# First-stage weights scaled by ScalarE into PSUM and split from there, and another order of the opening

### Which function is being tuned?

```python
batch, n_heads, seq, head_dim = (4, 8, 768, 48)   # 3072 tokens, d_model 384, d_ff 1536 and 2048
k_n = k / (np.linalg.norm(k, axis=-1, keepdims=True) + 1e-06)
for t in range(S):
    y[:, :, t] = np.einsum('bhd,bhde->bhe', q[:, :, t], state)
    v_old = np.einsum('bhde,bhd->bhe', state, kt)
    state = state + bt[:, :, :, None] * np.einsum('bhd,bhe->bhde', kt, vt - v_old)

rms = np.sqrt(np.mean(x * x, axis=-1, keepdims=True) + 1e-06)
xn = x / rms * rms_g
g = xn @ w_gate
x = (g * (1.0 / (1.0 + np.exp(-g))) * (xn @ w_val) @ w_out)

h = x @ w_in
sp = np.where(h > 20.0, h, np.log1p(np.exp(np.minimum(h, 20.0))))
out = h * np.tanh(sp) @ w_out
```

### Which lines change?

ScalarE now writes the scaled fp32 third into one of two PSUM banks (those that the gate and value products use later), waits for that write, and casts the high part from the bank; VectorE subtracts the high part from the bank. The stage buffer is free after ScalarE's first write, and the first MLP waits once for all 27 thirds. In the opening ScalarE loads its table first; VectorE clears fewer columns, and only the query tile, the powers and one small tile before it lets the others go; the diagonals and the masks come later (settle), and the second unit's keys are loaded behind the first unit's queries. GpSimd's first query subtraction waits for the first normalized keys.

```diff
--- before.py
+++ after.py
@@ -280,9 +280,11 @@
 
         s_const = sem("s_const")
         s_zero = sem("s_zero")
+        s_pads = sem("s_pads")
         s_carry = sem("s_carry")
         s_ready = sem("s_ready")
         s_stage = [sem("s_stage0"), sem("s_stage1")]
+        s_wup = sem("s_wup")
         s_whi = sem("s_whi")
         s_wlo = sem("s_wlo")
         s_k = [sem("s_k0"), sem("s_k1")]
@@ -427,6 +429,9 @@
         W_SPLIT = 3
         W_CHUNKS = [("g", k) for k in range(KT)] + [("v", k) for k in range(KT)] + [("o", c) for c in range(CH)]
 
+        def w_bank(k):
+            return (psG, psV)[k % 2]
+
         def weight_parts(kind, k):
             if kind == "g":
                 return wg_hi[:, k, :], wg_lo[:, k, :]
@@ -437,6 +442,7 @@
 
         W_STEPS = [("weights", (n, i)) for n in range(len(W_CHUNKS)) for i in range(W_SPLIT)]
         SET_UP = {c: W_STEPS[(c + 3) * len(W_STEPS) // 3:(c + 4) * len(W_STEPS) // 3] for c in (-3, -2, -1)}
+        SET_UP[-3] = [("diagonal", level) for level in range(4, LEVELS + 1)] + SET_UP[-3]
         X_SPLIT = (6, 8, 10)
         W2_T = 4
         W2_CHUNKS = [("i", k) for k in range(KT)] + [("o", c) for c in range(F2 // W2_T)]
@@ -466,10 +472,12 @@
         def w2_chunk_split(n):
             return w2_split(n, (W2_SPLIT if n < KT else W2O_SPLIT) - 1)
 
-        def phase1_slots(body, lead, first_x):
+        def phase1_slots(body, lead, settle, first_x):
 
 
             for c in range(-AHEAD, UNITS + 1):
+                if c == 1 - AHEAD:
+                    settle()
                 if c == UNITS:
                     first_x()
                 slot(Unit(c), body, UNITS, SET_UP.get(c, ()), lead)
@@ -520,7 +528,7 @@
             def load_w(n):
                 kind, k = W_CHUNKS[n]
                 if n >= 2:
-                    sp.wait_ge(s_wlo, W_SPLIT * (n - 1))
+                    sp.wait_ge(s_wup, W_SPLIT * (n - 1))
                 if kind == "o":
                     src = w_out.rearrange("(c t p) n -> c p t n", t=FT, p=P)[k]
                     dst = stage[:, n % 2, :].rearrange("p (t n) -> p t n", t=FT)
@@ -533,9 +541,9 @@
             sp.dma_start(ident[:, :], consts).then_inc(s_const, 16)
             sp.dma_start(const16[:, :, :], consts16.rearrange("p (n c) -> p n c", n=2 + LEVELS)).then_inc(s_const, 16)
             sp.dma_start(g_col[:, :], rms_g).then_inc(s_const, 16)
-            load_k(Unit(1))
             sp.wait_ge(s_ready, 1)
             load_q(Unit(0))
+            load_k(Unit(1))
             load_w(0)
             load_w(1)
             load_q(Unit(1))
@@ -609,6 +617,8 @@
                     pool.wait_ge(s_prep, prep_n(u, "sum"))
                     nc.gpsimd.tensor_tensor(small[:, 1, :], small[:, 0, :], powers[:, 0, :], ALU.pow).then_inc(s_len, 1)
                 elif step == "kn":
+                    if u.c == 0:
+                        pool.wait_ge(s_prep, prep_n(u, "kn"))
                     pool.wait_ge(s_qhi, u.count(1, 1))
                     nc.gpsimd.tensor_tensor(kq_lo[:, u.tri, :, 1, :], q_raw[:, u.par, :, :], kq_hi[:, u.tri, :, 1, :], ALU.subtract).then_inc(s_qlo, 1)
 
@@ -661,11 +671,13 @@
             def nothing(step, u):
                 pass
 
+            def settle():
+                pool.wait_ge(s_const, 48)
+                pool.wait_ge(s_causal, 1)
+
             pool.wait_ge(s_ready, 1)
-            pool.wait_ge(s_const, 48)
-            pool.wait_ge(s_causal, 1)
             phase1_slots({"prep": prep, "inv": inv, "chain": nothing, "norm": norm, "xT": xT, "mlp": nothing, "x2": nothing,
-                          "weights": nothing, "weights2": nothing}, POOL_LEAD, lambda: None)
+                          "diagonal": nothing, "weights": nothing, "weights2": nothing}, POOL_LEAD, settle, lambda: None)
 
 
         @block.scalar
@@ -799,7 +811,13 @@
                 kind, k = W_CHUNKS[n]
                 hi, _ = weight_parts(kind, k)
                 scale = O_SCALE if kind == "o" else g_col[:, k:k + 1]
-                nc.scalar.activation(hi[:, cols], stage[:, n % 2, cols], ACT.Copy, scale=scale).then_inc(s_whi, 1)
+                k = n * W_SPLIT + i
+                if k >= 2:
+                    act.wait_ge(s_wlo, k - 1)
+                up = w_bank(k)
+                nc.scalar.activation(up[:, :], stage[:, n % 2, cols], ACT.Copy, scale=scale).then_inc(s_wup, 1)
+                act.wait_ge(s_wup, k + 1)
+                nc.scalar.copy(hi[:, cols], up[:, :]).then_inc(s_whi, 1)
 
             def split_x(t, k):
                 loads = t.c // 2 + 1
@@ -817,17 +835,23 @@
                 hi, _, src = weight2_parts(n, i)
                 nc.scalar.activation(hi, src, ACT.Copy, scale=W_SCALE if n < KT else O_SCALE).then_inc(s_w2hi, 1)
 
-            act.wait_ge(s_const, 48)
-            act.wait_ge(s_ready, 1)
-            nc.scalar.preload_act_table_set("silu_and_others")
-            for level in range(2, LEVELS + 1):
+            def diagonal(level, _=None):
+
                 eye, dst = ident16, Pm[:, level - 2, :, :]
                 if level <= MASKED:
                     eye, dst = columns(eye, level, 1), columns(dst, level, 1)
                 nc.scalar.copy(dst, eye.unsqueeze(1).to_broadcast(list(dst.shape))).then_inc(s_eye, 1)
-            act.wait_ge(s_causal, 1)
+
+            def settle():
+                act.wait_ge(s_const, 48)
+                for level in (2, 3):
+                    diagonal(level)
+                act.wait_ge(s_causal, 1)
+
+            nc.scalar.preload_act_table_set("silu_and_others")
+            act.wait_ge(s_ready, 1)
             phase1_slots({"prep": prep, "inv": inv, "chain": chain, "norm": norm, "xT": xT, "mlp": mlp, "x2": x2_out,
-                               "weights": weights, "weights2": weights2}, ACT_LEAD, first_x)
+                               "diagonal": diagonal, "weights": weights, "weights2": weights2}, ACT_LEAD, settle, first_x)
 
 
             nc.scalar.preload_act_table_set("mish")
@@ -999,9 +1025,7 @@
                 cols = slice(i * DFF // W_SPLIT, (i + 1) * DFF // W_SPLIT)
                 kind, k = W_CHUNKS[n]
                 hi, lo = weight_parts(kind, k)
-                scale = O_SCALE if kind == "o" else g_col[:, k:k + 1]
-                nc.vector.scalar_tensor_tensor(lo[:, cols], stage[:, n % 2, cols], scale, hi[:, cols],
-                                               ALU.mult, ALU.subtract).then_inc(s_wlo, 1)
+                nc.vector.tensor_tensor(lo[:, cols], w_bank(n * W_SPLIT + i)[:, :], hi[:, cols], ALU.subtract).then_inc(s_wlo, 1)
 
             def split_x(t, k):
                 dve.wait_ge(s_xhi, t.count(KT, k + 1))
@@ -1019,22 +1043,27 @@
                 nc.vector.scalar_tensor_tensor(lo, src, W_SCALE if n < KT else O_SCALE, hi, ALU.mult, ALU.subtract).then_inc(s_w2lo, 1)
 
 
-            for x in (kc_hi[:, :, :, :], kc_lo[:, :, :, :], kn[:, :, :], q_raw[:, :, :, :], St[:, :, :], S_hi[:, :, :], S_lo[:, :, :]):
-                nc.vector.memset(x, 0.0).then_inc(s_zero, 1)
+            def settle():
+                dve.wait_ge(s_const, 48)
+                nc.vector.tensor_scalar(causal[:, 0, :], upper, -N_SCALE / K_SCALE ** 2, None, ALU.mult)
+                nc.vector.tensor_scalar(causal[:, 1, :], upper, N_SCALE / K_SCALE ** 2, None, ALU.mult)
+                masks = const16[:, 1:1 + LEVELS, :]
+                nc.vector.tensor_scalar(masks, masks, 1.0 / N_SCALE, None, ALU.mult)
+                nc.vector.tensor_scalar(g_col[:, :], g_col[:, :], W_SCALE, None, ALU.mult).then_inc(s_causal, 1)
+                dve.wait_ge(s_causal, 1)
+
+            nc.vector.memset(q_raw[:, :, :, :], 0.0).then_inc(s_zero, 1)
             nc.vector.memset(powers[:, 0, :], 0.5).then_inc(s_zero, 1)
             nc.vector.memset(powers[:, 1, :], -0.5).then_inc(s_zero, 1)
-            dve.wait_ge(s_zero, 9)
+            dve.wait_ge(s_zero, 3)
             nc.vector.memset(small_m[:, :], 0.0).then_inc(s_ready, 1)
+            pads = (kn[:, :, D:DP], kc_hi[:, :, :, D:DP], kc_lo[:, :, :, D:DP], St[:, :, :], S_hi[:, :, :], S_lo[:, :, :])
+            for x in pads:
+                nc.vector.memset(x, 0.0).then_inc(s_pads, 1)
             dve.wait_ge(s_ready, 1)
-            dve.wait_ge(s_const, 48)
-            nc.vector.tensor_scalar(causal[:, 0, :], upper, -N_SCALE / K_SCALE ** 2, None, ALU.mult)
-            nc.vector.tensor_scalar(causal[:, 1, :], upper, N_SCALE / K_SCALE ** 2, None, ALU.mult)
-            masks = const16[:, 1:1 + LEVELS, :]
-            nc.vector.tensor_scalar(masks, masks, 1.0 / N_SCALE, None, ALU.mult)
-            nc.vector.tensor_scalar(g_col[:, :], g_col[:, :], W_SCALE, None, ALU.mult).then_inc(s_causal, 1)
-            dve.wait_ge(s_causal, 1)
+            dve.wait_ge(s_pads, len(pads))
             phase1_slots({"prep": prep, "inv": inv, "chain": chain, "norm": norm, "xT": xT, "mlp": mlp, "x2": x2_out,
-                               "weights": weights, "weights2": weights2}, DVE_LEAD, first_x)
```

(11 more changed lines are left out.)

### What did one profiled run look like?

One profiled execution on the slowest core, in us unless ns is written; L12 is line 12 of the kernel. 1 busy time (PEld: TensorE's weight loads), 2 busy tenths in 40 slices (PEclk: granted clock), 3 DMA queues, 4 the chain that ended last, 5 costly groups with the idle time before them and its releaser, 6 DMA issues.

```text
span 1151.1 us, 36400 instructions
## 1 busy us (share of the span) xinstructions
PE 1088.1 (95%) x15969; PEld 845.7 (73%) x15969; DVE 621.1 (54%) x1045; ACT 631.3 (55%) x1217; POOL 459.3 (40%) x316
## 2 busy tenths in 40 slices
PE   2567899999999999999999999999999999999998
PEld 1345899999999999999999999984444444444443
DVE  5888677777777777777777763354222221222211
ACT  4456677776766676677766666455232333333322
POOL 2667666666666666666666663000000000000000
PEclk9678999999999999999999999999999999999999
DMA  4222011111111111111111100062000101010000
GB/s 132 89 82 57 17 30 31 31 30 31 30 31 31 30 31 30 31 31 31 31 30 31 30 17 23 14 218 69 28 28 11 45 1 55 1 56 1 24 5 28
DMA packets 40332, 44.47 MB, mean 39 GB/s; under 512 B 6000, under 2 KB 34288, under 8 KB 39792
## 3 DMA queue, kind: packets, MB, share of 16 engines
q1 hardware_dynamic: 40176, 42.15, 12.2%
HBM read 32.70 MB, written 9.44 MB: 37 GB/s over the span
## 4 chain that ended last, share of the span: by engine, by line
PE 90%; DVE 3%; POOL 2%; issue 2%; ACT 2%; DMA 0%; SPq 0%; ACTq 0%; DVEq 0%; POOLq 0%
PE bank L1231 25%; PE bank L1284 16%; PE bank L1269 16%; PE bank L1244 12%; PE bank L1108 3%; PE bank L1131 3%; PE bank L1147 2%; PE bank L1145 2%; PE bank L1195 1%; PE bank L1172 1%; POOL Noff L632 1%; PE bank L1191 1%; PE bank L1202 1%; PE bank L1088 1%; DVE bank L934 1%
## 5 line engine op out<-in xcount | busy, mean ns | idle before, releaser
L632 POOL TENSOR_TENSOR Noff<-NA_hi,const 128x512 f16<-128x512 f16 (+1 forms) x144 | 267.7, 1873 | 232.8 <-ACT NA_hi L685 231.8
L1044 DVE TENSOR_TENSOR g_lo<-gg,g_hi 128x512 f16<-128x512 f32 x96 | 66.4, 692 | 258.6 <-ACT gg L842 258.5
L839 ACT ACTIVATE g_hi<-bank 128x512 f16<-128x512 f32 x96 | 57.3, 597 | 235.4 <-PE bank L1269 235.4
L1231 PE MATMUL bank<-xT_hi,wg_hi 128*128 128x128 f16 x864 | 159.4, 219 | 0.7 <-DVE xT_lo L977 0.7
L1244 PE MATMUL bank<-hid_hi,wo_hi 128*128 128x128 f16 x864 | 158.4, 219 | 1.3 <-DVE hid_lo L994 1.3
L1231 PE MATMUL bank<-xT_hi,wv_hi 128*128 128x128 f16 x864 | 156.8, 219 | 2.8 <-DVE hid_lo L994 2.8
L1231 PE MATMUL bank<-xT_lo,wg_hi 128*128 128x128 f16 x864 | 159.3, 219 | 0.0
L1231 PE MATMUL bank<-xT_hi,wg_lo 128*128 128x128 f16 x864 | 159.3, 219 | 0.0
L1244 PE MATMUL bank<-hid_lo,wo_hi 128*128 128x128 f16 x864 | 158.1, 219 | 0.0
L1244 PE MATMUL bank<-hid_hi,wo_lo 128*128 128x128 f16 x864 | 158.0, 219 | 0.0
L1231 PE MATMUL bank<-xT_lo,wv_hi 128*128 128x128 f16 x864 | 156.5, 219 | 0.0
(11 more groups left out here) (151 smaller groups left out, 3018.2 us busy)
## 6 DMA issues: line engine op xcount, KB each, us to landing
stage<-w_out SPq DMA_DIRECT2D x7, 768.0 KB, 4.8
k_raw<-k_tok SPq DMA_DIRECT2D x24, 192.0 KB, 2.4
q_raw<-q_col SPq DMA_DIRECT2D x48, 96.0 KB, 2.7
v_raw<-v_tok SPq DMA_DIRECT2D x24, 192.0 KB, 2.8
x_col<-x2T SPq DMA_DIRECT2D x24, 192.0 KB, 2.1
xt<-x_col SPq DMA_DIRECT2D x6, 768.0 KB, 4.3
out_col<-ot SPq DMA_DIRECT2D x6, 768.0 KB, 3.5
stage<-w_in SPq DMA_DIRECT2D x3, 1024.0 KB, 5.0
```

Of the source, the lines that this page charges most:

```text
L632: nc.gpsimd.tensor_tensor(Noff[:, u.par, level % 2, hs, :], NA_hi[:, u.tri, hs, 0, :], mask, ALU.mult).then_inc(s_pm, 1)
L839: nc.scalar.activation(g_hi[:, x.f % 4, :], HB[x.f % 4][:, :], ACT.Mish, scale=1.0 / W_SCALE).then_inc(s_ghi, 1)
L1044: nc.vector.tensor_tensor(g_lo[:, x.f % 4, :], gg[:, x.f % 2, :], g_hi[:, x.f % 4, :], ALU.subtract).then_inc(s_glo, 1)
L1231: mm = nc.tensor.matmul(out[:, m * P:(m + 1) * P], w[:, k, f * P:(f + 1) * P], x[:, u.par, k, :], start=(k == 0 and i == 0), stop=(k == KT ...
```

### What were the times without the change?

| what | value |
|---|---|
| median of 3 runs | 1153.55 us (1153.28 to 1154.07) |
| profiled execution, its own time | 1153.02 us |
| its span | 1151.1 us |
| TensorE busy, whole span | 1088.1 us (95%) |
| VectorE, ScalarE, GpSimd busy | 621.1, 631.3, 459.3 us |
| 150 to 700 us: TensorE busy | 549.97 of 550.00 us, granted clock 1.00 |
| 50 to 60 us: TensorE, VectorE, ScalarE, GpSimd busy | 4.23, 8.80, 7.15, 4.87 of 10 us, clock 0.84 |
| 30 to 35 us: the same | 2.46, 2.44, 1.28, 5.00 of 5 us, clock 0.50 |
| first matmul of the first MLP | 108.34 us |
| last low part of the 27 weight thirds starts | 105.1 us |

### Faster or slower?

Change in run time: -0.98%.

The changed kernel takes 1142.04 us (median of 4 runs, 1140.88 to 1142.37), beside 1153.41 us for the kernel before on the same chip: 11.4 us less, a ratio of 0.9902 with a 95% interval from 0.9888 to 0.9917.

What follows compares the result with a forecast made beforehand. TensorE, busy 549.97 of 550.00 us from 150 to 700 us, was taken as the bound, so only the first 108 us could change: 1153.55 - 7 (opening) - 4 (weights) = 1142.5 us, range 1135 to 1149.

Steps and rivals of the forecast that it cites:

- 7 off for the opening: First key work up to the first key square: its path gets shorter, counted at 7 us after allowing for possible waits.
- 4 off for the weight splits: Weight splits in the set-up: VectorE's shorter subtractions against ScalarE's extra casts, net 4 us off.
- the step to the end: First 108 us, before the first gate matmuls: what is won or lost there shifts the end one for one.
- the 10 won and 16 spent: Weight splits: at least 10 us of VectorE saved, against 16 us more of ScalarE for 27 casts.
- the table load and the six diagonal copies: Opening: table load goes under the loads and the copies behind the first key square; 5.4 us leave the path.
- keys that are there early: Opening: the keys should be there near 3.5 us, worth 1.5 us more.
- a small VectorE operation that waited for GpSimd: Opening: tensor_scalar on small took 1.12 us beside a GpSimd subtraction that now waits; about 0.9 us goes.
- queries and copies coming back: Opening: copies return on ScalarE where it has gaps, queries and first weights may be waited for; hence 7 us counted.
- VectorE's saving: 27 low-part subtractions: at least 10 us, from 28.9 us with SBUF splits to 18.4 with PSUM operands.
- ScalarE's extra casts: Set-up: 27 casts of about 0.59 us, 16 us more where ScalarE is busy about half the time.
- The rival: Set-up: in-order ScalarE becomes the bound, all 16 us on the path against 11 won, about 1158 us; slower 0.04.

### Why was the prediction right?

The prediction was 1142.5 us, 7 off for the opening and 4 off for the weight splits, passed to the end one for one; measured were 1142.04 us, 11.4 off. Both parts and the step to the end were right in kind. The agreement to 0.5 us is in part luck: the 4 was not worked out from the 10 won and 16 spent that stood behind it, and each part, taken back alone, measures somewhat more than forecast (7.2 to 7.4 and 5.4 to 5.6), taken alone about as much (6.0 and 4.2).

**The main cause.** The kernel is faster because its set-up, which TensorE must wait for, is shorter at two places that add up: the first key work no longer stands behind the table load, the diagonal copies and the clears, and VectorE's subtraction of the weights' low parts no longer collides with GpSimd's work in SBUF. With the new opening alone the kernel took 1147.63 us, 6.0 less than before; with the new splits alone 1149.44 us, 4.2 less; with both 11.4 less. Their sum, 10.2, leaves 1.2 us, which the spread of those runs (1.9 and 2.6 us from lowest to highest) covers.

**The step from the set-up to the end held.** From 150 to 700 us TensorE is busy 549.78 of 550.00 us after the change (549.97 before). The state product of the second unit, at the end of the set-up, came 11.4 us earlier (107.74 to 96.31 us), as did the end, and in the runs with one part alone the two shifts agreed to within about 1 us.

**The opening, forecast at 7 us, measured at 6.0 alone and 7.2 to 7.4 on top of the new splits.** The mechanism was right. Its three terms were 5.4 us for the table load and the six diagonal copies, 1.5 for keys that are there early, and 0.9 for a small VectorE operation that waited for GpSimd: 7.8 in sum, and the key transposes came 8.1 us earlier (15.77 to 7.65 us). With ScalarE's old order put back, the changed kernel lost 5.5 us (1147.59 us); with all of VectorE's clears put back ahead of the go, 2.1 us (1144.11 us). The forecast held that queries and copies coming back might cost a little. The copies did, with 1.5 us on the chain of waits; but the first Gram product (the keys against the keys and the queries) came 8.9 us earlier (19.58 to 10.65 us), more than forecast, because a weight split stood ahead of VectorE's work for it in the kernel before, which began at 18.80 us where its input was there at 17.48, and now comes behind. With the old splits 2.7 us of the 8.9 was lost on the way, about 1 us of it where GpSimd's masks and splits from SBUF met.

**The weights, forecast at 4 us net, measured at 4.2 alone and 5.4 to 5.6 on top of the new opening.** VectorE's saving was forecast at 10 us at least, from medians; it was 15.7 (34.0 to 18.3 us for 27 low parts), because the mean of a split was 1.23 to 1.35 us with a few of 2.5 to 2.7. ScalarE's extra casts were as forecast: 27 of 586 ns, 16 us. The rival was that these 16 us would become the bound and the kernel end at 1158 us. Its mechanism is there: the chain between the first Gram product and the second unit's state product holds 35 us of ScalarE's work, 11 before, and the set-up now ends with the last weight third. Its size was wrong: with ScalarE's two passes kept and only VectorE's subtraction put back to SBUF, the kernel took 1149.42 us, 1.8 more than with the opening alone. So in that pair ScalarE's pass, with its waits for the banks and TensorE's one wait for all thirds, costs 1.8 us. The PSUM operand, with the earlier release of the stage, gives back 7.4 (1149.42 to 1142.04 us), and the difference is the net gain. What ScalarE's pass costs beside the short subtractions no run shows.

**Why the subtraction from SBUF was long.** Beside GpSimd a split took up to 2.7 us, alone 0.74; all 27 subtractions from PSUM took 0.64 to 0.69. In the kernel before, VectorE and GpSimd at one moment (start, length):

```profile
35.38 2.09 DVE L885 TENSOR_SCALAR small<-small 128x8 f32<-128x8 f32 x1 [2.78 <-POOL small L610]
```

```profile
35.33 2.11 POOL L632 TENSOR_TENSOR Noff<-NA_hi,const 128x1024 f16<-128x1024 f16 x1
```

An operation on 8 columns, 0.17 us when it is alone, starts 0.05 us after GpSimd's and lasts until GpSimd ends (37.47 and 37.44 us): it waited for the whole of it. The Trainium skill's page "SBUF — State Buffer", section "SBUF: two separate sides", says that VectorE and GpSimd share a port pair that is an exclusive lock for the whole of an instruction, and that VectorE needs it in two-port modes, or with two SBUF inputs while GpSimd's operation reads SBUF too. The trace agrees: the split with both inputs in SBUF is held (2.29 us in the run with the subtraction put back, ending 0.54 us after GpSimd), and the one with an input in PSUM is not (680 to 684 ns in the mean). In which mode the operation on 8 columns runs, no row shows. It works in the other direction too: GpSimd's Tt took 2.57 us behind a split, 2.13 in the changed kernel.

The change also swapped VectorE's operation, scalar_tensor_tensor for tensor_tensor; that this made the difference is ruled out by the changed kernel's own rows. While GpSimd computes two masks there, from 55.47 to 59.68 us, VectorE runs two tensor_tensors:

```profile
56.52 0.69 DVE L1028 TENSOR_TENSOR wv_lo<-bank,wv_hi 128x512 f16<-128x512 f32 x1 [1.06 <-ACT wv_hi L820]
...
57.73 2.36 DVE L920 TENSOR_TENSOR kn<-k_raw,small 128x384 f32<-128x384 f32 x1
```

The first has an input in PSUM and keeps its time; kn, with both in SBUF, takes 0.56 us alone and here ends 0.41 us after GpSimd. And the scalar_tensor_tensors with an input in PSUM (L934 in the kernel before) took 0.48 to 0.49 us each, all 24 of them, beside GpSimd's work (at 24.35 us, a mask from 23.54 to 24.69) and away from it.

**A rival that the traces rule out** is TensorE's clock. Over the first 96 us it was granted 0.78 before and 0.79 after. The runs with the opening alone and the splits alone had 0.94 and 0.93 and were slower than the changed kernel. Nor does the time follow the clock from run to run: nine runs of the kernel before had 0.979 to 0.991 over the whole span and took 1152.31 to 1154.44 us, and the fastest had 0.983.

**Open** are the remaining 1.7 us that the opening alone lost on the way, and whether the 1.2 us beyond the sum of the parts is more than spread. Three pieces of the change were not run alone: the order of the key and query loads, GpSimd's wait in the opening, and the first MLP's one wait for all thirds, at which TensorE sat idle for 2.58 us in the changed kernel.

### What carries over to other kernels?

Where VectorE's elementwise work with two SBUF inputs stands beside GpSimd's in a stretch that is on the path, look at the maximum of its durations beside the minimum: 0.74 and 2.7 us for one shape told of waits inside the instruction that no idle column shows. Moving one operand to PSUM by an engine that has gaps can be worth it even at an extra pass: here 16 us more of ScalarE cost 1.8 us of time and the short subtraction gave back 7.4. The helping engine then has to be watched, since the chain moves onto it. And what lies ahead of the first load's use (table loads, constants, clears) is worth most of its length when the rest of the kernel is one engine's unbroken work: here 8.9 us at the first Gram product were worth 6.0 to 7.4 at the end.

### What was not expected of the hardware?

The small tensor_scalar beside GpSimd's mask is still there after the change, at the second unit:

```profile
26.32 2.09 DVE L911 TENSOR_SCALAR small<-small 128x8 f32<-128x8 f32 x1 [1.44 <-POOL small L618]
```

It is 0.17 us of work that takes 2.09: GpSimd's mask runs from 26.27 to 28.38 us. Also, the granted clock of TensorE between 20 and 50 us was 1.00 and 0.98 in the runs with one part alone, and 0.62 before and 0.67 after (1.00 is 2.4 GHz and 0.50 is 1.2 GHz; a figure between is the mean of a stretch with both). The changed kernel is the fastest of the four, at a lower clock than the two with one part: in this stretch TensorE mostly waits (it is busy 16 to 17.5 of the 30 us in these four).
